# Block 0 of each sequence on its own 64 keys, and a mask of 128 columns

**Profile.** The page is one execution under the profiler, slowest core; times in us unless marked ns, Lnnn a source line. Parts: engine busy times, 40 slices in busy tenths (PEclk is TensorE's granted clock), DMA queues, the critical chain, the costliest instruction groups (busy, mean ns, idle before and its releaser), DMA issues.

```text
span 643.9 us, 11558 instructions
## 1 busy us (share of the span) xinstructions
PE 635.5 (99%) x3915; PEld 589.4 (92%) x3915; DVE 438.3 (68%) x1079; ACT 300.8 (47%) x738; POOL 140.9 (22%) x238
## 2 busy tenths in 40 slices
PE   7999999999999999999999999999999999999997
PEld 7899999999999999989999989988889988998886
DVE  5887988687776777766473656776756775755534
ACT  6866466343573334743356234453344453333421
POOL 4551337521324321353009500000000000000000
PEclk9999999999999999999999999999999999999999
DMA  8848244486434872346520364242443422522412
GB/s 219 233 76 175 67 137 130 107 184 129 113 110 122 178 135 84 110 131 172 137 77 1 111 147 153 94 137 65 135 162 97 157 74 66 164 66 66 164 34 98
DMA packets 190873, 77.49 MB, mean 120 GB/s; under 512 B 127328, under 2 KB 177056, under 8 KB 190816
## 3 DMA queue, kind: packets, MB, share of 16 engines
q1 hardware_dynamic: 190816, 76.76, 44.8%
HBM read 55.49 MB, written 21.23 MB: 119 GB/s over the span
## 4 chain that ended last, share of the span: by engine, by line
PE 93%; SPq 2%; DMA 2%; DVE 1%; ACT 0%; issue 0%; POOL 0%; DVEq 0%; POOLq 0%
PE ps L1344 68%; PE ps L1455 13%; PE ps L1424 5%; PE ps L1394 4%; SPq L515 2%; PE ps L1524 1%; DMA early<-in_moe_w_spatial_dram 1%; DMA att<-in_q_dram 0%; PE ps L1350 0%; PE ps L1404 0%; PE ps L1470 0%; PE ps L1469 0%; PE ps L1443 0%; DMA out_dram<-front 0%; DVE front L1243 0%
## 5 line engine op out<-in xcount | busy, mean ns | idle before, releaser
L1344 PE MATMUL ps<-arena 128*128 128x512 f32 (+2 forms) x2052 | 386.3, 341 | 0.0
L1344 PEld LDWEIGHTS ps<-arena 128*128 128x128 f32 x2052 | 328.9, 188 | 29.3
L1344 PE MATMUL ps<-att_r,arena 128*128 128x384 f32 x504 | 101.5, 336 | 0.0
L1344 PEld LDWEIGHTS ps<-att_r,arena 128*128 128x128 f32 x504 | 90.1, 188 | 7.0
L1455 PE MATMUL ps<-arena 128*128 128x288 f32 (+1 forms) x560 | 89.4, 316 | 0.0
L1455 PEld LDWEIGHTS ps<-arena 128*128 128x128 f32 x560 | 80.4, 188 | 4.0
L707 POOL TENSOR_SCALAR att<-att,rinv 128x128 f32<-128x128 f32 x144 | 53.2, 388 | 108.9 <-DVE rinv L1045 108.8
L806 ACT ACTIVATE att<-att,nmax 128x128 f32<-128x128 f32 x144 | 55.9, 391 | 28.5 <-DVE nmax L1034 28.2
L917 ACT ACTIVATE xT<-ps 128x384 f32<-128x384 f32 x54 | 26.5, 491 | 56.0 <-PE ps L1344 56.0
L1219 DVE TENSOR_TENSOR arena<-front,arena 128x1792 fp32r<-128x1792 f32 x16 | 32.4, 2024 | 19.6 <-ACT arena L909 19.5
L1034 DVE CUSTOM_DVE_ANT_0 att<-ps,mask 128x128 f32<-128x128 f32 x144 | 33.1, 285 | 11.8 <-PE ps L1394 10.2
(11 more groups left out here) (115 smaller groups left out, 679.9 us busy)
## 6 DMA issues: line engine op xcount, KB each, us to landing
front<-in_moe_w_ch_dram SPq DMA_DIRECT2D x18, 512.0 KB, 4.6
prob_blocks<-att SPq DMA_DIRECT2D x27, 256.0 KB, 2.3
att<-prob_blocks SPq DMA_DIRECT2D x108, 64.0 KB, 2.0
u_scratch<-uy SPq DMA_DIRECT2D x16, 288.0 KB, 3.4
front<-in_moe_w_ch_dram SPq DMA_DIRECT2D x18, 256.0 KB, 2.7
front<-in_moe_w_ch_dram SPq DMA_DIRECT2D x36, 128.0 KB, 3.3
early<-u_rows SPq DMA_DIRECT2D x18, 256.0 KB, 5.2
att<-in_v_dram SPq DMA_DIRECT2D x16, 256.0 KB, 3.3
```

The lines of the kernel that those rows point to most:

```text
L1344: ins = pe.matmul(dst, w[a], x[c], start=first and n == 0, stop=last and n == 2, skip_group_check=True)
```

**Starting point.**

| what | value |
|---|---|
| time, median of 3 runs | 646.36 us (645.66 to 647.05) |
| the profiled execution: its time, its span | 646.47 us, 643.9 us |
| busy: PE, PEld | 635.5 us (99%), 589.4 us (92%) |
| busy: DVE, ACT, POOL | 438.3 us (68%), 300.8 us (47%), 140.9 us (22%) |
| granted clock of TensorE | full in all 40 slices of the span |
| ACT L806 exponential, 128x128 (144 times); ACT L862, 128x512 | mean 391 ns; 628 ns |
| POOL L707 division, 128x128 (144 times); POOL L725, 128x512 | mean 388 ns; 618 ns |
| DVE L1034 masking, 128x128 (144 times); DVE L1054, 128x512 | mean 285 ns; 685 ns |
| PE L1394, scores (288 times) | 37.4 us busy in all |

**Task.**

```python
B, H, S, D = 4, 8, 576, 64            # batch, heads, sequence, head size
window = 64
scores = scale * np.matmul(q, k.transpose(0, 1, 3, 2))
rel = pos[:, None] - pos[None, :]
mask = (rel >= 0) & (rel < window)
scores = np.where(mask, scores, -1000000000.0)
scores = scores - np.max(scores, axis=-1, keepdims=True)
attn = np.exp(scores)
attn = attn / (np.sum(attn, axis=-1, keepdims=True) + 1e-09)
x = np.matmul(attn, v)                # then heads are joined to rows of 512
h = np.maximum(x @ w_in, 0.0)         # gMLP: split into u and v, v normalised,
gated = u * (w_spatial @ v_n + b)     # mixed over tokens, gated
y = gated @ w_out
u = y + token_mlp(y)                  # mixer: an MLP over tokens,
out = u + np.maximum(u @ w_ch1, 0.0) @ w_ch2   # then one over channels
```

**Modification.** Block 0 of each batch uses keys 0 to 63 alone: scores are 64 columns wide for each pair, masking, exponential and division work on 128 x 64, the transpose gives 64 rows, the way through DRAM carries 2 of 4 blocks of 32 keys, and the product with v contracts over 64 rows. The mask is 128 columns wide, and block 0 reads its last 64. The transfers' semaphore counts follow. All other blocks are computed as before.

```diff
--- before.py
+++ after.py
@@ -196,7 +196,7 @@
         vr = sb("vr", [P, 2, G])
         gate = sb("gate", [P, 2, HALF])
         bias = sb("bias", [P, S])
-        mask = sb("mask", [P, P + WINDOW])
+        mask = sb("mask", [P, P])
         ident = sb("ident", [P, P])
         xT3 = xT[:, :].rearrange("p (k n) -> p k n", k=KD)
         uy3 = uy[:, :].rearrange("p (k n) -> p k n", k=KD)
@@ -474,6 +474,14 @@
 
             return sum(n % 2 == g % 2 for n in range(BL, g + 1))
 
+        def back_total(g):
+
+            return sum(16 * keys_of(n % BL) // 32 for n in range(BL, g + 1) if n % 2 == g % 2)
+
+        def keys_of(blk):
+
+            return P if blk else WINDOW
+
         def nat_entry(kind, b, t):
             return (2 * NT - 1) * b + 2 * t + (kind == "K")
 
@@ -582,12 +590,14 @@
                 if kind == "pw":
                     g = BL * b + x
                     sp.wait_ge(prob_turned, PROB_TURNED["pt", b, x])
-                    sp.dma_start(prob_dram[g % 2].rearrange("j q n -> q j n"), pT[:, g % 2, :].rearrange("q (j n) -> q j n", j=4)) \
+                    nj = keys_of(x) // 32
+                    sp.dma_start(prob_dram[g % 2, 0:nj].rearrange("j q n -> q j n"),
+                                 pT[:, g % 2, 0:nj * P].rearrange("q (j n) -> q j n", j=nj)) \
                         .then_inc(prob_out_dram[g % 2], 16)
                 if kind == "pr":
                     g = BL * b + x
                     sp.wait_ge(prob_out_dram[g % 2], 16 * back_count(g))
-                    for j in range(4):
+                    for j in range(keys_of(x) // 32):
                         sp.dma_start(pT[32 * j:32 * j + 32, g % 2, :].rearrange("c (i n) -> c i n", i=4),
                                      prob_dram[g % 2, j].rearrange("(i c) n -> c i n", c=32)).then_inc(prob_back[g % 2], 16)
                 if kind == "sr":
@@ -684,10 +694,10 @@
                                pattern=[[-1, P]], channel_multiplier=1).then_inc(ident_set, 1)
 
             pool.affine_select(out=mask[:, :], in_=mask[:, :], compare_op=ALU.is_ge, fill=-1e9 / SCALE, base=WINDOW,
-                               pattern=[[-1, P + WINDOW]], channel_multiplier=1).then_inc(const_set, 1)
+                               pattern=[[-1, P]], channel_multiplier=1).then_inc(const_set, 1)
             pool.wait_ge(const_set, 3)
             pool.affine_select(out=mask[:, :], in_=mask[:, :], compare_op=ALU.is_ge, fill=-1e9 / SCALE, base=-1,
-                               pattern=[[1, P + WINDOW]], channel_multiplier=-1).then_inc(const_set, 1)
+                               pattern=[[1, P]], channel_multiplier=-1).then_inc(const_set, 1)
             pool.wait_ge(const_set, 4)
             pool.memset(qd[D:P, :, :, :, 0, :], 0.0).then_inc(const_set, 1)
             pool.wait_ge(const_set, 5)
@@ -703,7 +713,7 @@
                 pool.wait_ge(rinv_done, g + 1)
                 apart(pool)
                 for p in range(PAIRS):
-                    x = prob[:, g % 3, P * p:P * (p + 1)]
+                    x = prob[:, g % 3, P * p:P * p + keys_of(blk)]
                     ins = pool.tensor_scalar(x, x, rinv[:, g % 3, p:p + 1], 1.0, ALU.mult, ALU.mult)
                 ins.then_inc(prob_done, 1)
 
@@ -1032,8 +1042,8 @@
                 apart(dve)
                 for p in range(PAIRS):
                     ins = dve.tensor_tensor_reduce(
-                        out=prob[:, g % 3, P * p:P * (p + 1)], in0=ps[:, 4 + g % 2, P * p:P * (p + 1)],
-                        in1=mask[:, 0:P] if blk else mask[:, WINDOW:WINDOW + P], scale=-SCALE, scalar=3e38, op0=ALU.add, op1=ALU.min,
+                        out=prob[:, g % 3, P * p:P * p + keys_of(blk)], in0=ps[:, 4 + g % 2, P * p:P * p + keys_of(blk)],
+                        in1=mask[:, P - keys_of(blk):P], scale=-SCALE, scalar=3e38, op0=ALU.add, op1=ALU.min,
                         accum_out=nmax[:, g % 3, p:p + 1])
                 ins.then_inc(masked, 1)
 
@@ -1051,7 +1061,7 @@
                     b0, blk0 = divmod(g - 2, BL)
                     dve.wait_ge(*use_full("V", b0, blk0))
                 dve.wait_ge(*use_full("T", b, blk))
-                dve.tensor_copy(pT[:, g % 2, :], tp[:, bank, :]).then_inc(tp_dve, 1)
+                dve.tensor_copy(pT[0:keys_of(blk), g % 2, :], tp[0:keys_of(blk), bank, :]).then_inc(tp_dve, 1)
 
             def turn_prob(b, blk):
 
@@ -1060,8 +1070,9 @@
                 dve.wait_ge(*use_full("V", b0, blk0))
                 apart(dve)
                 dve.wait_ge(prob_done, g + 1)
-                dve.transpose(pT[:, g % 2, :].rearrange("q (j p r) -> q p j r", j=4, p=PAIRS),
-                              prob[:, g % 3, :].rearrange("q (p j r) -> q p j r", p=PAIRS, j=4)).then_inc(prob_turned, 1)
+                nj = keys_of(blk) // 32
+                dve.transpose(pT[:, g % 2, 0:nj * P].rearrange("q (j p r) -> q p j r", j=nj, p=PAIRS),
+                              prob[:, g % 3, :].rearrange("q (p j r) -> q p j r", p=PAIRS, j=4)[:, :, 0:nj]).then_inc(prob_turned, 1)
 
             def x_low(t):
                 dve.wait_ge(x_hi, t + 1)
@@ -1391,8 +1402,8 @@
                     pe.wait_ge(*use_free("Z", b, t))
                 at = WINDOW * max(blk - 1, 0)
                 for p in range(PAIRS):
-                    ins = pe.matmul(ps[:, 4 + g % 2, P * p:P * (p + 1)],
-                                    qd[:, g // 2 % 2, g % 2, p].rearrange("p h n -> p (h n)"), kT[:, p, at:at + P],
+                    ins = pe.matmul(ps[:, 4 + g % 2, P * p:P * p + keys_of(blk)],
+                                    qd[:, g // 2 % 2, g % 2, p].rearrange("p h n -> p (h n)"), kT[:, p, at:at + keys_of(blk)],
                                     start=True, stop=True)
                 ins.then_inc(sc_full, 1)
 
@@ -1401,7 +1412,7 @@
                 bank = take_tp("T", b, blk)
                 pe.wait_ge(prob_done, g + 1)
                 for p in range(PAIRS):
-                    ins = pe.transpose(tp[:, bank, P * p:P * (p + 1)], prob[:, g % 3, P * p:P * (p + 1)], ident[:, :])
+                    ins = pe.transpose(tp[0:keys_of(blk), bank, P * p:P * (p + 1)], prob[:, g % 3, P * p:P * p + keys_of(blk)], ident[:, :])
                 ins.then_inc(tp_full, 1)
 
             def values(b, blk):
@@ -1418,11 +1429,11 @@
                     pe.wait_ge(*use_free("T", b, blk))
                     keys = pT[:, g % 2, :].rearrange("k (p n) -> k p n", p=PAIRS)
                 else:
-                    pe.wait_ge(prob_back[g % 2], 64 * back_count(g))
+                    pe.wait_ge(prob_back[g % 2], back_total(g))
                     keys = pT[:, g % 2, :].rearrange("k (i p r) -> k p i r", i=4, p=PAIRS)
                 for p in range(PAIRS):
-                    ins = pe.matmul(tp[:, bank, P * p:P * (p + 1)], window[:, P * p:P * (p + 1)],
-                                    keys[:, p], start=True, stop=True)
+                    ins = pe.matmul(tp[:, bank, P * p:P * (p + 1)], window[0:keys_of(blk), P * p:P * (p + 1)],
+                                    keys[0:keys_of(blk), p], start=True, stop=True)
                 ins.then_inc(tp_full, 1)
 
             def take_acc(u):
```

**Effect.** About level: a run takes 0.21% more time than it did.

The changed kernel takes 647.27 us, the median of 14 runs (646.45 to 649.06), against 646.01 us for the kernel before in its 14 runs (645.43 to 647.05). The ratio is 1.0021 with a 95% interval of 1.0013 to 1.0028, so 0.8 to 1.8 us slower. The prediction was 645.4 us, with a range up to 646.6, and gave "slower by over 0.2%" a chance of 0.06; the measured 0.21% lies at that edge, with an interval on both sides of it.

What follows compares the result with a forecast made beforehand. The prediction took TensorE to bound the kernel, busy 635.5 of 643.9 us. It summed 646.36 - 0.6 (prologue) - 0.4 (scores of block 0) = 645.4 us, range 644.1 to 646.6.

Steps and rivals of the forecast that it cites:

- The prologue, forecast to gain 0.6 us: Block 0's chain before the first batch's products: half the keys saves 0.6 us kept, 0.9 at best, 0.2 at least.
- The scores of 64 columns: Block 0's scores, 8 passes in each of 4 batches: halved streaming could save 1.5 us in all, 0.4 counted.
- 60 to 40: Block 0's scores: odds that the weight load sets the pass, so nothing goes, against streaming, where half goes, 1.5 us.
- the prediction's own 0.11 us a pass: Block 0's scores: a group of 8 takes 0.97 us from first load to last end, 0.11 us a pass.
- Work taken from the other engines and from the transfers in batches 1 to 3: VectorE, ScalarE, GpSimd and transfers in batches 1 to 3: their savings should bring nothing, since TensorE hardly waits on them.
- The strongest way to the slower side: Prologue: transfers freed earlier collide with the weights, TensorE waits 2 us longer at 27 us, for 648.4 us.

**Why the prediction was wrong.**

**Main cause: the product with v over 64 rows.** The diff shortens the contraction of block 0's product with v from 128 to 64 rows. The prediction had no term for it and gave no reason for that; this is the step that failed. The number of passes and their columns stay the same, and in a stream of its own height a 64-row pass takes as long as one of 128 rows (0.11 us from start to start). But TensorE runs this product between matmuls of 128 rows, and at each change of height the next weight load is not pulled ahead of its matmul: both start together, and the first two passes take 0.41 us from start to start where they otherwise take 0.22. That is 0.19 us, twice a batch: 0.38 us in batch 1, 0.39 in batch 2, 0.38 in batch 3 and 0.33 in the prologue (from the scores ahead of the product to the scores behind it 2.63 us, 2.30 before), 1.5 us in all. The whole change measured 1.3 us slower (0.8 to 1.8). The runs show it both ways: that line alone in the kernel before made it 1.1 to 2.3 us slower (ratio 1.0026), and the changed kernel with 128 rows in this product came back to the time of the kernel before (ratio 0.9996). With the height switched four times a batch in place of two, and half as many 64-row passes, the same stretches took 0.77 to 0.78 us more instead of 0.38 to 0.39.

The Trainium skill, "TensorEngine Tiling (Array Packing)", section "Key Properties", says that changing the tiling mode drains TensorE; in the list of that page 64 x 128 and 128 x 128 are different modes. The traces agree in that the cost comes by the switch, with the 0.19 us above. In the same list 128 x 64 is a mode of its own too, and a change to weights of 64 columns and back costs nothing in these traces (0.11 us a pass throughout, at 104, 187 and 272 us), so here it is the rows alone that count. That the wait inside the array is a drain, no row here shows directly.

**What the rows of before would have told.** The kernel before goes to 64 rows once, for the transposes of the last piece of the spatial weights. Its PE timeline there:

```profile
38.20 1.06 PE L1424 MATMUL ps<-att 128*128 128x128 f32 x8
39.19 0.51 PE L1443 MATMUL ps<-ident,early 64*128 64x64 f32 x5
```

The product with v takes 0.99 us from its start to that of the transposes with 64 rows. Eight passes with 128-row neighbours take 0.89 us (the scores of batch 2, 166.55 to 167.44 us before). That 0.10 us is what the way into a 64-row tile shows in the changed kernel too (0.98 us in place of 0.89 in batch 2). The weight load of those transposes starts with its matmul too (39.19 us both), and so does the load behind them, back at 128 rows (39.63 us both). It was there to be read.

**The prologue, forecast to gain 0.6 us: 0.4 us in the trace, too little to see in the times.** The prediction had the time saved on block 0's chain (scores, masking, exponential, division, transpose) kept. After, PE's timeline:

```profile
12.32 0.62 PE L1415 MATMUL ps<-ident,att 128*64 128x128 f32 x4 [0.21 <-POOL att L717]
12.78 0.60 PE L1379 MATMUL ps<-ident,att 128*128 128x128 f32 x4
14.47 0.66 PE L1415 MATMUL ps<-ident,att 128*128 128x128 f32 x4 [1.08 <-POOL att L717]
```

The absolute times mislead here, because block 0's scores start at 7.01 us after and at 6.74 before. The transposes ahead of them ran at 0.21 us a pass up to 6.7 us, where those of before kept 0.11 from 5.1 us on (the profile has the granted clock full in both); in the kernel before with only the product's line changed, which is the same program up to there, it was 0.11 from 4.5 us on and the scores started at 6.43 us. So this start moves by 0.3 us between executions of the same code, and whether the change has a part in it isn't shown. Counted from the start of block 0's scores, the first transposes of probabilities come after 5.31 us where they came after 6.05 (0.74 us gained), the second after 7.46 where they came after 7.89 (0.43 us gained). In the two kernels with 64 rows in the product and the rest as before it is 6.05 and 7.90 to 7.91 us, and in the changed kernel with 128 rows 5.32 and 7.48 us. The wait on block 0's division shrank from 0.64 to 0.21 us, but the next, on the division of block 1, which is full size, grew from 0.75 to 1.08 us. What is left is kept: at the product with v at 38 us the changed kernel is 31.16 us behind its first scores, the one with only the product's line changed 31.62 us. So of the 0.6 us some 0.4 were there, and with the 1.5 us of the switches they give about the 1.3 us that was measured. The times alone do not show the gain: without the 64-row product the changed kernel was 0.2 us faster than the kernel before by the medians, with an interval from 0.8 us faster to 0.3 slower.

The savings themselves were a little larger than forecast. The forecast said 0.04, 0.04 and 0.07 us for each pair on ScalarE, GpSimd and VectorE, and the halves now take (mean ns):

```profile
L816 ACT ACTIVATE att<-att,nmax 128x64 f32<-128x64 f32 x16 | 5.4, 337 | 6.8 <-DVE nmax L1044 6.8
L717 POOL TENSOR_SCALAR att<-att,rinv 128x64 f32<-128x64 f32 x16 | 4.7, 318 | 33.8 <-DVE rinv L1055 33.8
...
L1044 DVE CUSTOM_DVE_ANT_0 att<-ps,mask 128x64 f32<-128x64 f32 x16 | 2.6, 221 | 5.3 <-PE ps L1405 5.3
```

against 391, 388 and 285 ns for the full width before: 54, 70 and 64 ns less, or 0.75 us over the four pairs where 0.6 was forecast.

**The scores of 64 columns, 0.4 us counted of a possible 1.5: nothing that can be told.** The step was a weighing, 60 to 40 that the weight load and not the streaming of columns sets the pace. (By the prediction's own 0.11 us a pass, half of 32 passes would be 1.8 us and not 1.5, and 40% of 1.5 is 0.6 and not 0.4.) In batch 2 the scores of blocks 0 and 1 after are

```profile
148.14 1.95 PE L1405 MATMUL ps<-att 128*128 128x64 f32 x16
149.84 0.90 PE L1466 MATMUL ps<-arena 128*128 128x288 f32 x5
```

1.70 us from start to start, and 1.70 us before too (148.54 to 150.24), though eight of the 16 passes are half as wide. The single passes start 0.11 us apart at either width. In batch 3 it is 1.70 us in both as well. In batch 1, where block 0's scores stand alone between products, the group of 8 took 0.81 us with 64 columns (65.45 to 66.26). With 128 columns it took 0.89 us in the kernel with only the product's line changed (65.34 to 66.23) and 0.81 us in the one with four switches (65.90 to 66.71). In the prologue it was 0.94 us with 64 columns (7.01 to 7.95), and 1.07 us before (6.74 to 7.81), 1.13 and 0.96 us in the other two kernels with 128. So 128 columns took as little as 64 did, within 0.02 us, and the gain counted here was not there. That the weight load sets the pass fits this, but was not measured by itself.

**Work taken from the other engines and from the transfers in batches 1 to 3: no gain.** That was forecast and holds: the whole change without its 64-row product has the ratio 0.9996 (0.9987 to 1.0005) to the kernel before.

**A wait that is not the change's.** In the profiled execution of before TensorE waited 0.49 us at 66 us for the queries of batch 1, and the chain of waits of before runs through that load. After, this wait is gone and the kernel starts the scores at 65.45 instead of 66.13 us. The kernel before with nothing but the product's line changed has no such wait either (65.34 us), and the changed kernel with 128 rows has 0.26 us of it. So it does not go with the change. It goes far to say why the two profiled spans differ by 0.4 us only (643.9 and 644.3) while the medians differ by 1.3.

**The strongest way to the slower side, as named, did not come.** It was a collision of transfers at 27 us, worth 2 us. The transposes of the spatial weights start at 27.22 us, where they started at 27.30 before, with no wait ahead of them.

**What to carry to other kernels.**

A contraction over fewer rows saved nothing on TensorE by itself here, and where its neighbours have 128 rows it costs a switch in and a switch out, 0.38 us a pair. If part of the keys is masked, keep the matmul at its full height. It then needs zeros in the rows of the masked keys. The kernel before has them from its full-width exponentials; the changed kernel with 128 rows in this product leaves them out (those rows hold old values, so block 0's output is not the reference's), and no run here has the price of putting them there. Before narrowing the work of an engine that waits in a pipeline of blocks, look at the next block's wait: here 0.74 us gained on the first block was 0.43 us at the second. And before reading a gain of some tenths of a microsecond off two traces, look for a third in which that part is unchanged: block 0's scores differed by 0.08 us in batch 1 and by 0.17 us in the prologue between kernels in which they are the same.

**What the runs showed of the hardware.**

- A change of the weight tile's rows between 128 and 64 costs TensorE 0.19 us, the way in and the way out alike (0.38 to 0.39 for two in batches 1 to 3, 0.77 to 0.78 for four). The first weight load behind it starts with its matmul and not 0.11 us ahead of it, and the first two passes come 0.20 and 0.21 us after the one before instead of 0.11.
- A change of the weight tile's columns from 128 to 64 and back shows no such cost. In the changed kernel four transposes with 128*64 weights stand between products with 128*128; they take 0.43 us (104.23 to 104.66), 0.11 us a pass, and both changes have their load pulled 0.10 to 0.11 us ahead:

```profile
104.12 0.44 PEld L1535 LDWEIGHTS ps<-ident,uy 128*64 128x64 f32 x4
104.23 0.60 PE L1535 MATMUL ps<-ident,uy 128*64 128x128 f32 x4
104.56 0.97 PEld L1435 LDWEIGHTS ps<-att 128*128 128x128 f32 x8
104.66 1.06 PE L1435 MATMUL ps<-att 128*128 128x128 f32 x8
```

- Eight f32 passes of 64 columns and eight of 128 in one stream took 1.70 us, as 16 of 128 columns did. Recorded durations differ (217 ns at the least against 270), the spacing of 0.11 us doesn't.
